# Order of loads, GpSimd's pause and the softmax order of tile 0 in a fused attention and two-MLP kernel

**Profiler page.** One profiled execution on the slowest core, in us unless ns is written; L12 is line 12 of the kernel. 1 busy time (PEld: TensorE's weight loads), 2 busy tenths in 40 slices (PEclk: granted clock), 3 DMA queues, 4 the chain that ended last, 5 costly groups with the idle time before them and its releaser, 6 DMA issues.

```text
span 1392.5 us, 25702 instructions
## 1 busy us (share of the span) xinstructions
PE 1380.7 (99%) x9896; PEld 1202.5 (86%) x9896; DVE 956.4 (69%) x1719; ACT 734.8 (53%) x1411; POOL 91.4 (7%) x86
## 2 busy tenths in 40 slices
PE   8999999999999999999999999999999999999999
PEld 6778888888888888888888889999999999999998
DVE  7877888878888878788886666735545464554633
ACT  5557566666666566566665765434334343334432
POOL 6960000000000000000000000200000000000000
PEclk9999999999999999999999999999999999999999
DMA  6522112121222121212110438644636355454532
GB/s 219 161 83 84 66 65 90 48 88 64 78 75 69 62 91 46 102 51 87 66 54 31 151 117 317 233 157 132 196 125 204 128 167 166 152 181 138 167 129 91
DMA packets 89834, 164.74 MB, mean 118 GB/s; under 512 B 9968, under 2 KB 10224, under 8 KB 89712
## 3 DMA queue, kind: packets, MB, share of 16 engines
q1 hardware_dynamic: 89424, 162.57, 35.0%
q10 hardware_dynamic: 288, 0.52, 0.1%
HBM read 127.66 MB, written 35.39 MB: 117 GB/s over the span
## 4 chain that ended last, share of the span: by engine, by line
PE 94%; DVE 3%; ACT 1%; DMA 1%; issue 0%; POOL 0%; POOLq 0%; DVEq 0%; ACTq 0%
PE pair L483 22%; PE pair L484 21%; PE pair L485 21%; PE pair L594 9%; PE pair L597 9%; PE pair L596 9%; PE pair L539 1%; PE pair L501 1%; DVE gsum L1117 1%; DMA res_win<-w_scratch 1%; DVE expo L1112 1%; DVE gsum L1120 0%; DVE row_max L962 0%; DVE row_sum L975 0%; PE pair L637 0%
## 5 line engine op out<-in xcount | busy, mean ns | idle before, releaser
L594 PE MATMUL pair<-t_hi,res_win 128*128 128x256 f32 x882 | 244.0, 277 | 0.8 <-DMA res_win<-w_scratch 0.8
L597 PE MATMUL pair<-t_lo,res_win 128*128 128x256 f32 x882 | 243.8, 276 | 0.0
L596 PE MATMUL pair<-t_hi,res_win 128*128 128x256 f32 x882 | 243.8, 276 | 0.0
L483 PE MATMUL pair<-x_hi,win_hi 128*128 128x512 f32 x576 | 228.8, 397 | 1.1 <-DVE gsum L1120 1.0
L483 PE MATMUL pair<-g_hi,wout_hi 128*128 128x512 f32 x576 | 224.4, 390 | 2.4 <-DVE g_lo L1016 2.4
L485 PE MATMUL pair<-x_lo,win_hi 128*128 128x512 f32 x576 | 224.6, 390 | 0.0
L484 PE MATMUL pair<-x_hi,win_lo 128*128 128x512 f32 x576 | 224.5, 390 | 0.0
L485 PE MATMUL pair<-g_lo,wout_hi 128*128 128x512 f32 x576 | 224.1, 389 | 0.0
L484 PE MATMUL pair<-g_hi,wout_lo 128*128 128x512 f32 x576 | 224.1, 389 | 0.0
L773 ACT CAST g_hi<-gsum 128x512 fp32r<-128x512 f32 x144 | 89.5, 621 | 234.3 <-DVE gsum L1120 229.7
L594 PEld LDWEIGHTS pair<-t_hi,res_win 128*128 128x128 f32 x882 | 165.6, 188 | 1.4 <-issue 0.9
(11 more groups left out here) (122 smaller groups left out, 2308.0 us busy)
## 6 DMA issues: line engine op xcount, KB each, us to landing
res_win<-w_scratch SPq DMA_DIRECT2D x273, 256.0 KB, 3.4
w_scratch<-combo SPq DMA_DIRECT2D x63, 256.0 KB, 2.0
y_scratch<-stage SPq DMA_DIRECT2D x36, 256.0 KB, 2.4
y_raw<-y_scratch SPq DMA_DIRECT2D x36, 256.0 KB, 4.2
out_dram<-stage SPq DMA_DIRECT2D x35, 256.0 KB, 2.0
q_sb<-q_dram SPq DMA_DIRECT2D x34, 256.0 KB, 3.2
v_sb<-v_dram SPq DMA_DIRECT2D x34, 256.0 KB, 3.2
k_sb<-k_dram SPq DMA_DIRECT2D x32, 256.0 KB, 3.8
```

The source lines that it names most:

```text
L483: pe.matmul(ps, w_hi, x_hi_, start=start, stop=False)
L594: pe.matmul(ps, hi, t_hi[:, i, kt], start=opens and kt == 0, stop=False, skip_group_check=True)
L596: pe.matmul(ps, lo, t_hi[:, i, kt], start=False, stop=False, skip_group_check=True)
L597: mm = pe.matmul(ps, hi, t_lo[:, i, kt], start=False, stop=kt == 1, skip_group_check=True)
```

**Starting point.**

| what | value |
|---|---|
| median of 3 runs | 1394.59 us (1394.17 to 1394.64) |
| the profiled execution | 1394.33 us, its span 1392.5 us |
| TensorE matmul busy | 1380.7 us, 99% of the span |
| VectorE busy | 956.4 us, 69% |
| ScalarE busy | 734.8 us, 53% |
| GpSimd busy | 91.4 us, 7% |
| granted TensorE clock | 9 tenths or more in all 40 slices |

**Reference program.**

```python
scores = scale * np.matmul(q_c, k_c.transpose(0, 1, 2, 4, 3))     # chunks of 64 tokens, heads of 64
scores = scores - np.max(scores, axis=-1, keepdims=True)
attn = np.exp(scores)
attn = attn / (np.sum(attn, axis=-1, keepdims=True) + 1e-09)
x = matmul(attn, v_c)                                             # to 4608 tokens x 512
h = x @ w_in                                                      # 512 -> 2048
g = np.maximum(h, 0.0) + np.log1p(np.exp(-np.abs(h)))
x = g @ w_out                                                     # 2048 -> 512
h = np.maximum(np.maximum(x @ w1, x @ w2), x @ w3)                # 512 -> 768
out = h @ w_out2                                                  # 768 -> 512
```

**Change tried.** SyncE: at the start of stage two, resident block 7, y of tile 1 and the first raw weight blocks of w_out2 are loaded after the first streamed blocks instead of before them. GpSimd: its pause before weight block 4 ends with the first g_lo instead of the difference (logs minus excess) of block 0; in the prologue it adds 1e-9 to the first two sums. TensorE: one burst of four filler transposes is left out. VectorE: the prologue's softmax steps stand in another order, and in tile 0 the normalisation of three bursts moves to the next block, behind its g_lo. row_sum and row_den get two buffers.

```diff
-        row_sum = sb("row_sum", [P, CH])
-        row_den = sb("row_den", [P, CH])
+        row_sum = sb("row_sum", [P, 2, CH])
+        row_den = sb("row_den", [P, 2, CH])
...
 # SyncE
             sp.wait_ge(y_step, KT * FB * NT)
-            load_resident(7)
             store_y(NT - 1, range(KT - 1))
-            for i in range(N1, N1 + RAW):
-                load_weights(i)
             for t in range(NT):
-                if t < NT - 1:
+                if 0 < t < NT - 1:
                     sp.wait_ge(t_split, 7 * (t + 1))
                     load_y(t + 1)
                 for c, q_ in enumerate(STREAMED):
...
+                    if t == 0 and c == 0:
+                        load_resident(7)
+                        sp.wait_ge(t_split, 7)
+                        load_y(1)
+                        for i in range(N1, N1 + RAW):
+                            load_weights(i)
...
 # GpSimd
                     for kt in range(KT):
+                        if kt < 2:
+                            pool.wait_ge(sum_done, kt + 1)
+                            nc.gpsimd.tensor_scalar(row_den[:, kt % 2], row_sum[:, kt % 2], 1e-9, None, ALU.add)\
+                                .then_inc(den_done, 1)
                         pool.wait_ge(inv_done, kt + 1)
...
                 if i == 4:
-                    pool.wait_ge(rest_done, 1)
+                    pool.wait_ge(g_split, 1)
...
 # TensorE, prologue
-                if kt < KT - 1:
+                if kt < 2:
                     keep_busy(att_ps0[kt], 4)
...
 # VectorE, tile(t, slot, first, last, ahead)
                     if f >= 1:
                         split_g(t, f - 1)
+                    if first and f - 1 in bursts:
+                        normalise(t + 1, bursts[f - 1] + 1, probs[:])
...
-                    if scored_next:
+                    if scored_next and (not first or f == FB - 1):
                         normalise(*scored_next, probs[:])
...
 # VectorE, prologue
-            shift(0, 0, att_ps0[0], probs0[0], False, False)
-            for kt in range(KT):
-                if kt < KT - 1:
-                    shift(0, kt + 1, att_ps0[kt + 1], probs0[kt + 1], False, False)
-                normalise(0, kt, probs0[kt])
+            for kt in range(2):
+                take_max(0, kt, att_ps0[kt])
+                take_off(0, kt, att_ps0[kt], probs0[kt])
+            for kt in range(2):
+                add_up(0, kt, probs0[kt])
+                take_max(0, kt + 2, att_ps0[kt + 2])
+                invert(0, kt)
+                take_off(0, kt + 2, att_ps0[kt + 2], probs0[kt + 2])
+            for kt in range(2, KT):
+                add_up(0, kt, probs0[kt])
+                dve.wait_ge(sum_done, kt + 1)
+                nc.vector.tensor_scalar(row_den[:, kt % 2], row_sum[:, kt % 2], 1e-9, None, ALU.add)\
+                    .then_inc(den_done, 1)
+                invert(0, kt)
```

More of the change, by code:

```diff
@@ L76, in build @@
         row_max = sb("row_max", [P, 2, CH])
-        row_sum = sb("row_sum", [P, CH])
-        row_den = sb("row_den", [P, CH])
+        row_sum = sb("row_sum", [P, 2, CH])
+        row_den = sb("row_den", [P, 2, CH])
         row_inv = sb("row_inv", [P, 2, CH])
-        sb("to_512", [P, 48])
+        sb("to_512", [P, 32])
         stage = sb("stage", [P, 3, TOK])
@@ L952, in _, with take_max, take_off @@
         def _(dve):
[L954 to L960, removed]
-                maxima = row_max[:, kt % 2].rearrange("p (a j) -> p a j", a=2)
[L962 to L967, removed]
+            def take_max(t, kt, ps):
+                dve.wait_ge(scores_ready, KT * t + kt + 1)
+                nc.vector.tensor_reduce(row_max[:, kt % 2].rearrange("p (a j) -> p a j", a=2), scored(ps),
+                                        AX_X, ALU.max).then_inc(max_done, 1)
+            def take_off(t, kt, ps, probs_n):
+                dve.wait_ge(max_done, KT * t + kt + 1)
+                maxima = row_max[:, kt % 2].rearrange("p (a j) -> p a j", a=2)
                 nc.vector.tensor_tensor(probs_n.rearrange("p (j a k) -> p a j k", a=2, k=D), scored(ps),
@@ L970, in shift, with add_up, invert @@
                                         ALU.subtract).then_inc(shifted, 1)
+            def shift(t, kt, probs_n):
+                n = KT * t + kt
+                dve.wait_ge(x_hi_done, n)
+                take_max(t, kt, att_ps)
+                dve.wait_ge(turned, min(n, PE_TURNS))
+                if n > PE_TURNS:
+                    dve.wait_ge(probs_turned, 2 * (n - PE_TURNS))
+                take_off(t, kt, att_ps, probs_n)
+            def add_up(t, kt, probs_n):
+                n = KT * t + kt
+                dve.wait_ge(exp_done, n + 1)
+                nc.vector.tensor_reduce(row_sum[:, kt % 2], groups(probs_n), AX_X, ALU.add)\
+                    .then_inc(sum_done, 1)
+            def invert(t, kt):
+                dve.wait_ge(den_done, KT * t + kt + 1)
+                if t == 0 and kt >= 2:
+                    dve.wait_ge(probs_ready, kt - 1)
+                nc.vector.reciprocal(row_inv[:, kt % 2], row_den[:, kt % 2]).then_inc(inv_done, 1)
             def normalise(t, kt, probs_n):
                 n = KT * t + kt
-                dve.wait_ge(exp_done, n + 1)
-                nc.vector.tensor_reduce(row_sum[:], groups(probs_n), AX_X, ALU.add)\
-                    .then_inc(sum_done, 1)
+                add_up(t, kt, probs_n)
                 dve.wait_ge(sum_done, n + 1)
-                nc.vector.tensor_scalar(row_den[:], row_sum[:], 1e-9, None, ALU.add)\
+                nc.vector.tensor_scalar(row_den[:, kt % 2], row_sum[:, kt % 2], 1e-9, None, ALU.add)\
                     .then_inc(den_done, 1)
[L980 to L987, removed]
+                invert(t, kt)
                 dve.wait_ge(inv_done, n + 1)
@@ L1106, in tile @@
                     if scored_next:
-                        shift(*scored_next, att_ps, probs[:], True, True)
+                        shift(*scored_next, probs[:])
                     k = combo_at(t, f)
@@ L1149, in _ @@
                 split_x(0, kt, 0, att_ps0[kt])
-            shift(1, 0, att_ps, probs[:], True, False)
+            take_max(1, 0, att_ps)
+            dve.wait_ge(turned, KT)
+            take_off(1, 0, att_ps, probs[:])
             tile(0, 0, True, False, True)
```

**Effect.** The edit hardly moved the run time (+0.18%).

| | before | changed |
|---|---|---|
| median | 1394.62 us, 16 runs | 1397.25 us, 16 runs |
| lowest to highest | 1393.17 to 1395.46 us | 1395.07 to 1399.53 us |
| span of the profiled execution | 1392.5 us | 1395.3 us |
| TensorE matmul busy | 1380.7 us | 1380.8 us |

The changed kernel is slower: ratio 1.0018, 95% interval 1.0011 to 1.0025. Its runs also scatter over 4.5 us, where those of before scatter over 2.3 us.

A forecast was written before the change was run, and what follows sets the result against it. TensorE was taken to bound the kernel, idle only a few microseconds where the change acts. Tile 0's -1.7 us and the loads' -0.6 us summed to -2.3 us, giving 1392.3 us, range 1390.6 to 1394.3.

The forecast's parts named there:

- The step that failed: Start of stage two: loads queued behind the streamed block remove TensorE's 0.76 us wait, little risk at the next block: -0.6 us.
- the way to the other side: Delayed prologue group and later weight splits each open 1 to 2 us waits, next streamed block late: about 1395.5 us; slower 0.04.
- Tile 0, forecast -1.7 us: Tile 0: normalise behind g_lo and a longer GpSimd pause remove 2.4 us of g_lo waits; 0.7 us returns as gsum waits.
- The prologue, counted as 0: Prologue: group 0's probs about 0.4 us later, last group about as before, last turn some 0.1 us earlier; counted 0.

**Why the prediction was wrong.**

**The main cause.** Stage two works in quads of 4.76 us (seven products each), and the weights of quads 4, 6 and 8 are streamed through one slot. The changed kernel is slower because its load order puts 14 loads (resident weight block 7, y of tile 1, three raw weight blocks, 3.67 MB) into SyncE's program between the streamed block of quad 4 and that of quad 6. From the first of these loads going out to the landing of quad 6's first load it took 14.4 us, TensorE was ready after 10.4 us, and so it waited 4.06 us at quad 6. With those loads put back, and all else changed, the kernel took 1391.87 us instead of 1397.25 us; the load order alone, on the kernel before, took 1399.15 us against 1394.48 us; with half of the 14 put back (resident block 7) it took 1391.68 us.

**The step that failed** is the one on the loads: "the 0.76 us wait should go, with little risk at the next streamed block: -0.6 us". The first half is right: quads 4 and 5 gain 1.26 us. The second is wrong by sign and size: quad 6 loses 5.67 us. The loads behind quad 4's block were taken as out of the way; but quad 6's block stands right behind them, and their bytes (3.67 MB) were not set against the time until it is needed. The trace of the kernel before has these loads, 256 KB each, and the rate of full DMA engines, 398 GB/s from 860 to 870 us. The wait was named as part of the way to the other side, and given as a small part of an unlikely case. Nor does the other order that was run show the -0.6 us: with resident block 7 alone put back quad 4 no longer waits, but quad 8 waits 1.24 us, and 1391.68 us can't be told from the 1391.87 us with all of them put back.

**The clock** was no term of the sum. Behind the 4.06 us of idle the granted clock showed 0.50 of full speed (1.2 GHz of 2.4) from 884 to 886 us and 0.71 from 886 to 888 us, and that is about the rest of quad 6's loss, 1.6 us. In the one profiled execution of the load order alone TensorE idled 3.37 us, its matmuls kept their full pace behind it within 4%, and the loss was little more than the wait.

**Tile 0, forecast -1.7 us: the number is about right, its working is not.** The forecast took away the three waits of TensorE for g_lo (the low part of g; 2.4 us) and let 0.7 us come back as waits for gsum (the sum that becomes g). The three went, but the waits for gsum grew from 1.0 to 3.5 us in the changed kernel, and to 2.8 or 2.9 us in the three other kernels with this code in tile 0: 1.8 to 2.5 us came back. By the time from the start of tile 0 to that of tile 1, tile 0 still gained 0.9 us in the changed kernel's profile, which has a wait of 0.72 us for gsum that the others lack, and 1.8 us in the three others. A listed wait is thus not what it costs: a recorded matmul lasts 0.39 us here and the next starts 0.23 us after it, but idle counts from the recorded end. By the starts of TensorE's output products, with the loads put back, the first g_lo wait (0.62 us) gave back 0.8 us, the second (0.89 us, with 1.77 us for gsum in its place) 0.1 us, the third (0.86 us, with 0.38 us in its place) 0.9 us. That this comes to -1.8 us beside a forecast of -1.7 us is partly luck. The normalisation still runs beside GpSimd and still delays VectorE; only what it delays has changed, from g_lo to gsum.

**The prologue, counted as 0: right within its noise.** The hidden product of block 0 is ready 0.36 us earlier in the changed kernel, 0.51 us earlier with the loads put back, 0.49 us earlier with resident block 7 put back, and 0.32 us later with y and the raw blocks moved on, and the prologue is the same in the four; the kernel before with the load order alone, whose prologue isn't changed, had it 0.47 us later. From one profile to another it thus moves by as much as the change could have moved it.

**The sum.** Without the load term the forecast was -1.7 us; all parts but the load order together measured -2.6 us (1391.87 against 1394.48 us). The direction of the whole was lost by one term that was +5 us and not -0.6 us.

**What to carry to other kernels.**

When loads are moved behind a more urgent one, look for the next urgent one that they now stand ahead of. Sum the bytes in front of it and its own, divide by the rate that the trace shows with full DMA engines, and compare with the time from the first of them going out to its first use. As an estimate from these traces: 14 loads and the block's own seven are 5.5 MB, 14.1 us at 390 GB/s, against 10.4 us, and TensorE waited 4.06 us; with seven loads fewer it is 9.4 us, and the two kernels that had seven fewer didn't wait there. The bytes in front alone (9.4 us for the 14) would have looked harmless.

Waits on the issuing engine count as well as bytes: a load that must wait for its buffer holds all that follow in that program. With y and the raw blocks moved behind quad 6's block SyncE waited 7.1 us for GpSimd, with the DMA engines at a busy share of 0.37, TensorE waited 8.35 us at quad 8, and the kernel took 1402.39 us.

What counts is how much stands ahead of each urgent block: with all 14 loads ahead of quad 4's block the kernel took 1391.87 us, with seven on either side of it 1391.68 us, with all 14 behind it 1397.25 us.

**What the runs showed of the hardware.**

A wait of TensorE can cost more than its length: 4.06 us of idle cost 5.67 us, and 8.35 and 0.57 us of idle (with y and the raw blocks moved on) cost 11.2 us by the markers of quads 7 and 8, with the granted clock at 0.50 from 895 to 900 us; 3.37 us of idle cost 3.51 us, with matmuls starting 0.11 to 0.12 us apart behind it and not 0.21 us. The Trainium skill, page "Advanced Engine Details and Errata", section "Clock Domains", says that the array's clock is gated to 1.2 GHz when idle; the 0.50 agrees, and the run with 3.37 us shows that not every idle stretch brings it.

An addition over eight values a partition on VectorE took 0.17 us with GpSimd idle and up to 1.25 us beside it.
